# Routing of most tokens moved ahead of the last dense product, and the order of weight loads changed, in a fused attention and mixture-of-experts kernel

**Profile.** The page is one execution under the profiler, slowest core; times in us unless marked ns, Lnnn a source line. Parts: engine busy times, 40 slices in busy tenths (PEclk is TensorE's granted clock), DMA queues, the critical chain, the costliest instruction groups (busy, mean ns, idle before and its releaser), DMA issues.

```text
span 1319.5 us, 24153 instructions
## 1 busy us (share of the span) xinstructions
PE 1207.2 (91%) x8520; PEld 1074.2 (81%) x8520; DVE 903.5 (68%) x1991; ACT 708.9 (54%) x1472; POOL 651.9 (49%) x609
## 2 busy tenths in 40 slices
PE   4566799899999899999989999999956999998998
PEld 3455699899799799879979988989845888887886
DVE  5999999889798798888979888800453233444500
ACT  4767776566677567667656666632102433333432
POOL 3656654344445344445534443422306577877833
PEclk8877899899999999999989999999967999999999
DMA  4322121411231221122132022024325144443200
GB/s 123 86 71 49 47 60 32 110 31 25 72 91 28 71 71 35 42 71 67 24 85 69 15 63 66 22 73 168 109 87 183 33 170 172 164 142 124 96 18 11
DMA packets 151283, 101.46 MB, mean 77 GB/s; under 512 B 81597, under 2 KB 130749, under 8 KB 151168
## 3 DMA queue, kind: packets, MB, share of 16 engines
q1 hardware_dynamic: 144544, 83.93, 22.0%
q0 software_dynamic: 4000, 11.28, 2.5%
q10 hardware_dynamic: 2624, 4.72, 1.0%
HBM read 90.46 MB, written 11.27 MB: 77 GB/s over the span
## 4 chain that ended last, share of the span: by engine, by line
PE 82%; DMA 3%; DVE 2%; SPq 1%; issue 1%; ACT 0%; POOL 0%; ACTq 0%; POOLq 0%; DVEq 0%
PE mB L1164 23%; PE mB L1177 13%; PE sB L1306 7%; PE sB L1210 7%; PE mB L1306 7%; PE oB L1233 6%; PE tB L1265 6%; PE mB L1311 3%; PE sB L1311 3%; DMA wo<-in_moe_w_out_dram 2%; PE tB L1339 2%; PE mB L1186 1%; PE tB L1127 1%; PE oB L1249 1%; PE oB L1298 1%; DVE e_lo L835 1%
## 5 line engine op out<-in xcount | busy, mean ns | idle before, releaser
L618 POOL TENSOR_TENSOR score<-score,under 128x576 f32<-128x576 f32 x144 | 185.3, 1287 | 255.2 <-ACT under L1016 255.0
L787 DVE MAX8 top<-work 128x8 f32<-128x576 f32 x432 | 304.3, 746 | 0.0
L1164 PE MATMUL mB<-x_hi,w_hi 128*128 128x256 f32 (+1 forms) x768 | 234.0, 305 | 0.0
L1164 PE MATMUL mB<-x_lo,w_hi 128*128 128x256 f32 (+1 forms) x768 | 227.2, 296 | 0.0
L1164 PE MATMUL mB<-x_hi,w_lo 128*128 128x256 f32 (+1 forms) x768 | 227.2, 296 | 0.0
L1177 PE MATMUL mB<-hT,wo 128*128 128x256 f32 (+1 forms) x768 | 201.8, 417 | 13.8 <-DMA wo<-in_moe_w_out_dram 13.8
L799 DVE MATCH_REPLACE8 work<-top,work 128x576 f32<-128x576 f32 x288 | 211.9, 744 | 0.0
L834 DVE CAST e_hi<-e_raw 128x4096 fp32r<-128x4096 f32 x16 | 47.1, 2943 | 210.6 <-SPq L584 125.9
L1177 PEld LDWEIGHTS mB<-hT,wo 128*128 128x128 f32 x768 | 146.9, 197 | 52.8 <-issue 15.6
L787 DVE MAX8 top<-score 128x8 f32<-128x576 f32 x144 | 106.1, 752 | 89.4 <-ACT score L999 89.4
L999 ACT COPY score<-sB 128x576 f32<-128x576 f32 x144 | 91.9, 638 | 115.6 <-PE sB L1210 115.4
(11 more groups left out here) (144 smaller groups left out, 2444.2 us busy)
## 6 DMA issues: line engine op xcount, KB each, us to landing
e_raw<-in_moe_w_dram SPq DMA_DIRECT2D x16, 2048.0 KB, 11.9
wo<-in_moe_w_out_dram SPq DMA_DIRECT2D x32, 768.0 KB, 5.1
vsb<-in_v_dram SPq DMA_DIRECT2D x64, 128.0 KB, 2.6
kraw<-in_k_dram SPq DMA_DIRECT2D x32, 128.0 KB, 2.5
qraw<-in_q_dram SPq DMA_DIRECT2D x64, 64.0 KB, 2.1
rows_dram<-yrow ACTq DMA_DIRECT2D x16, 256.0 KB, 2.0
hT<-in_moe_w_a_dram SPq DMA_DIRECT2D x12, 256.0 KB, 3.0
hT<-in_moe_w_b_dram SPq DMA_DIRECT2D x12, 256.0 KB, 2.6
```

Source lines behind the costliest of these rows:

```text
L618: pool.tensor_tensor(score[:, m % RING, 0:S], score[:, m % RING, 0:S], under[:, :], ALU.subtract).then_inc(masked, 1)
L787: ins = dve.max(best8, src)
L1164: ins = pe.matmul(bank[:, 0:size], ww[:, w, kk, at], x[:, kk, 0:size], start=n == 0, stop=n == 3 * KD - 1)
```

**Old kernel.**

- time, median of 3: 1323.11 us
- profiled execution: its time, its span: 1321.26 us, 1319.5 us
- TensorE matmul busy: 1207.2 us, 91% of the span
- VectorE, ScalarE, GpSimd busy: 903.5, 708.9, 651.9 us
- mean granted TensorE clock: 0.957 of full speed
- chain that ended last: PE; DMA; DVE: 82%; 3%; 2%

**Task.**

```python
scores = scale * q @ k.T                      # (4, 8, 576, 576), float32
kth = np.partition(scores, -32, axis=-1)[..., -32:-31]
attn = softmax(where(scores >= kth, scores, -1e9))
x = (attn @ v).transpose(0, 2, 1, 3).reshape(2304, 512)
x = ((x @ w_a) * (x @ w_b)) @ w_out           # 512 -> 1536 -> 512
logits = x @ w_gate                           # 8 experts
expert_idx = argmax(logits); gate_w = softmax(logits)[expert_idx]
for e in range(8):
    out[mask_e] = gate_w * (relu(x[mask_e] @ w1[e]) @ w2[e])   # 512 -> 1024 -> 512
```

**Patch.**

1. In SP's queue the `wo` loads of a slot are issued ahead of its q, k and v loads.
2. The logits and rows of the last three of the 20 tiles leave the dense plan. Their logits are summed part by part as each `y` part is copied, and the copies of their rows use three places in place of one.
3. The other 17 tiles are routed while the last chunk's dense layer runs on TensorE: VectorE chooses their expert, TensorE counts them in a slot of that stretch (`early_counts`), and VectorE makes their ranks and one-hot rows. The first expert's weights are split in two parts around it.
4. The ranks of the last three tiles are summed on TensorE on top of the counts of the 17 (`early_base`, `late_rank`). Tile numbers stay multiples of 128, rounded by adding a large constant.
5. The sums with the one-hot matrices are parted: tokens first (in F32R, 26 columns), then gates (high and low parts, 52 columns). The gather waits for the tokens' list and the source rows. `is_row` lies elsewhere, no longer under `xg`.
6. GpSimd makes its constant tables at slot 7 of the last round. The turn of the second gathered tile stands behind the first tile's first product.

```diff
 SP, batch(g), slot s:
+                    if g > 0:
+                        if s in (5, 6):
+                            load_wo(g - 1, 0, s - 3)
+                        if s in (8, 9):
+                            load_wo(g - 1, 1, s - 8)
+                        if s in (23, 25):
+                            load_wo(g - 1, 1, s // 2 - 9 if s == 23 else 3)
+                    if g < B and s in (28, 30):
+                        load_wo(g, 0, s // 2 - 14)
                     if g < B:
...
-                    if g > 0:
-                        if s in (5, 6):
-                            load_wo(g - 1, 0, s - 3)
...
 GpSimd:
+                    if s == X_SLOT[1] and g == B:
+                        routing_tables()
...
-            pool.wait_ge(index_ready, 2)
+            pool.wait_ge(row_ready, 1)
             pool.wait_ge(rows_out, 16 * RT)
 VectorE:
+            copied(dve, ("logits", 0, POSTS[0] - 1), B)
+            choose(logit3, early)
+            dve.sem_inc(onehot_early, 1)
...
+            made(dve, ("b", 1, KF - 1), B)
+            dve.wait_ge(ew_in, 32)
+            split_part(0, 0, W1_SIZE)
+            dve.wait_ge(counts_done, 1)
...
+            step(dve.tensor_copy(base[:, :], running_e[:, :, EARLY - 1]))
+            dve.sem_inc(base_ready, 1)
...
+            rows_within(early)
+            split_part(0, W1_SIZE, W2_SIZE)
+            dve.sem_inc(w_ready, 1)
+            dve.wait_ge(late_logits, 1)
+            choose(logits, late)
+            dve.sem_inc(onehot_late, 1)
+            step(dve.tensor_tensor(shifted[:, late, :], logits, wide(best[:, late], LATE), ALU.subtract))
             dve.sem_inc(shifted_ready, 1)
+            dve.wait_ge(ranks_done, 1)
...
+            for r in range(0, RT, R_GROUP):
+                g = slice(r, r + R_GROUP)
+                step(dve.tensor_tensor(is_tile[:, g, :], place128..., over_tiles(slot128[:, g]), ALU.is_equal))
+                step(dve.tensor_tensor(of_token[:, g, :], is_tile[:, g, :], over_tiles(token[:, g]), ALU.mult))
+                dve.sem_inc(of_token_ready, 1)
             dve.wait_ge(exp_ready, 1)
...
+            step(dve.tensor_copy(gate_hi[:, :], gate[:, :]))
+            dve.wait_ge(tokens_done, 1)
+            step(dve.tensor_copy(from_row[:, :], tB[:, 512:512 + MT]))
+            dve.sem_inc(row_ready, 1)
+            step(dve.tensor_tensor(gate_lo[:, :], gate[:, :], gate_hi[:, :].bitcast(F32), ALU.subtract))
...
+            dve.sem_inc(of_gate_ready, 1)
 TensorE:
+                    if g == B:
+                        if s == COUNTS_AT:
+                            early_counts()
+                        if s == BASE_AT:
+                            early_base()
+                        if s - 1 in Y_END[:KD - 1]:
+                            late_logit(Y_END.index(s - 1))
...
+            late_logit(KD - 1)
+            late_turn(0)
+            late_turn(1)
+            pe.wait_ge(onehot_late, 1)
...
+            late_turn(2)
             for r in range(RT):
                 if r % R_GROUP == 0:
-                    pe.wait_ge(is_ready, 3 * (r // R_GROUP + 1))
-                ins = pe.matmul(mB[:, 2, 0:2 * MT], is_row[:, r, :], of_tile[:, r, :],
+                    pe.wait_ge(of_token_ready, r // R_GROUP + 1)
+                ins = pe.matmul(tB[:, 512:512 + MTP], is_row[valid(r), r, :], of_token[valid(r), r, :],
                                 start=r == 0, stop=r == RT - 1)
+            ins.then_inc(tokens_done, 1)
+            pe.wait_ge(of_gate_ready, 1)
+            for r in range(RT):
+                ins = pe.matmul(tB[:, 0:2 * MTP], is_row[valid(r), r, :], of_gate[valid(r), r, :, :]...,
+                                start=r == 0, stop=r == RT - 1)
+            ins.then_inc(gates_done, 1)
             turn_x(0)
-            turn_x(1)
```

More of the change, by code:

```diff
@@ L31 @@
 STEEP = 2.0 ** 80
+TO_128 = 1.5 * 2.0 ** 30
 LAG_EXP, LAG_REC, LAG_TURN, LAG_V, LAG_X = 4, 4, 5, 6, 8
@@ L107, in program @@
     RT = B * sum(POSTS)
+    LATE = POSTS[1]
+    EARLY = RT - LATE
     TP = P
@@ L110, in program @@
     MT = N // P + E - 1
-    R_GROUP = RT // 4
+    MTP = MT + MT % 2
+    R_GROUP = RT // 2
     assert D == 64 and H * D == DM and 2 * REST == P and MAIN == 4 and PAIRS == 4
@@ L204, in program @@
         xgT_lo = sb("xgT_lo", [P, 2, DM], F32R)
+        with ExitStack() as routing:
+            is_row = routing.enter_context(nc.sbuf_tensor("is_row", [TP, RT, P], F32R))
         h = sb("h", [P, F1])
@@ L214, in program @@
         ones = sb("ones", [TP, TP])
-        count = sb("count", [TP, P])
+        down = sb("down", [TP, P])
+        place128 = sb("place128", [TP, MTP])
         token = sb("token", [TP, RT])
@@ L221, in program @@
         gate = sb("gate", [TP, RT])
+        gate_hi = sb("gate_hi", [TP, RT], F32R)
+        gate_lo = sb("gate_lo", [TP, RT])
+        first8 = sb("first8", [TP, RT])
         onehot = sb("onehot", [TP, RT, E])
[L223 to L228, removed]
+        running = sb("running", [TP, EARLY, E])
+        picked = sb("picked", [TP, RT, E])
+        total_e = sb("total_e", [TP, E, EARLY])
+        running_e = sb("running_e", [TP, E, EARLY])
+        onward = sb("onward", [TP, E, EARLY])
+        base = sb("base", [TP, E])
+        rounded = sb("rounded", [TP, E])
+        filled = sb("filled", [TP, 1 + E])
         tile_end = sb("tile_end", [TP, E])
         tile_start = sb("tile_start", [TP, E])
+        start_f = sb("start_f", [1, E])
         start_i = sb("start_i", [1, E], I32)
@@ L234, in program @@
         expert_i = sb("expert_i", [1, MT], I32)
[L235 to L241, removed]
+        rank = sb("rank", [TP, RT])
+        near = sb("near", [TP, RT])
+        floor128 = sb("floor128", [TP, RT])
+        minus_within = sb("minus_within", [TP, RT])
+        slot128 = sb("slot128", [TP, RT])
+        is_tile = sb("is_tile", [TP, RT, MTP])
+        of_token = sb("of_token", [TP, RT, MTP], F32R)
+        of_gate = sb("of_gate", [TP, RT, 2, MTP], F32R)
+        gate_sb = sb("gate_sb", [P, MT])
         from_row = sb("from_row", [P, MT], U32)
@@ L402, in dense_units, with at_end @@
         def dense_units(g, s):
-            return [u for u in PLAN[s] if (0 <= g < B if young(u) else 0 < g <= B)]
+            return [u for u in PLAN[s] if (0 <= g < B if young(u) else 0 < g <= B) and not at_end(u, g)]
+        def at_end(u, g):
+            return g == B and u[0] in ("post", "logits", "rows") and u[1] == 1
         def of_batch(u, g):
@@ L416, in uses_of @@
             if g == B:
-                return [u for u in order if u not in first], len(first) + (g - 1) * len(order)
+                rest = [u for u in order if u not in first and not at_end(u, g)]
+                return rest, len(first) + (g - 1) * len(order)
             return order, (g - 1) * len(order) + len(first)
@@ L437, in bank_of @@
             return USES.index(use) % 3
-        def short(ap, form, **sizes):
-            ap = ap.rearrange(form, i=sum(POSTS), **sizes)
-            return ap[REST:P, :, sum(POSTS) - 1:sum(POSTS)]
+        Y_END = [next(s for s in range(SLOTS) if any(u[:3] == ("y", 1, d) and u[4] == KF for u in PLAN[s]))
+                 for d in range(KD)]
+        COUNTS_AT = next(s for s in range(SLOTS) if ("post", 0, POSTS[0] - 1) in PLAN[s]) + 3
+        BASE_AT = Y_END[KD - 2]
+        AT_TAIL = slice(REST, P)
         X_SLOT = (BEGIN[PAIRS] + LAG_X, LAG_X - 1)
-        INITS = 13
+        INITS = 12
         block = ctx.enter_context(nc.Block())
@@ L647, in lower_x, with routing_tables @@
                                    x_hi[:, :, 0:SIZES[c]].bitcast(F32), ALU.subtract).then_inc(x_low, 1)
+            def routing_tables():
+                pool.wait_ge(x_high, 2 * B)
+                pool.wait_ge(x_low, 2 * B)
+                pool.iota(rank8[:, :], pattern=[[-1, E]], base=E, channel_multiplier=0,
+                          allow_small_or_imprecise_dtypes=True).then_inc(pool_set, 1)
+                pool.memset(ones[:, :], 1.0).then_inc(pool_set, 1)
+                pool.memset(before[:, :], 0.0).then_inc(ident_steps, 1)
+                pool.wait_ge(ident_steps, 2)
+                pool.affine_select(out=before[:, :], in_=before[:, :], compare_op=ALU.is_ge, fill=1.0, base=0,
+                                   pattern=[[-1, TP]], channel_multiplier=1).then_inc(pool_set, 1)
+                pool.iota(down[:, :], pattern=[[-1, P]], base=0, channel_multiplier=0,
+                          allow_small_or_imprecise_dtypes=True).then_inc(pool_set, 1)
+                pool.iota(place128[:, :], pattern=[[P, MTP]], base=0, channel_multiplier=0,
+                          allow_small_or_imprecise_dtypes=True).then_inc(pool_set, 1)
+                pool.iota(token[:, :], pattern=[[S, B], [P, sum(POSTS)]], base=1, channel_multiplier=1,
+                          allow_small_or_imprecise_dtypes=True).then_inc(ident_steps, 1)
+                pool.wait_ge(ident_steps, 3)
```

(207 more changed lines are left out.)

50 lines of the change are left out of this document (14 added, 36 removed).

**Estimate beforehand.** TensorE was taken to bound the kernel in both places where the change acts. 11 to 12 us from the output weights' stops and net 14 us at the end made 26 us together: 1297 us, range 1288 to 1309.

**Effect.** New time over old: 0.9772, so faster.

The changed kernel takes 1293.47 us (median of 4 runs, 1292.85 to 1294.14) against 1323.01 us of the kernel before on the same chip: 29.5 us less, a ratio of 0.9772 with a 95% interval of 0.976 to 0.9783. Its profiled execution took 1293.98 us with a span of 1291.8 us.

The account below looks back on a forecast made before the run.

Parts of the forecast that it names:

- the order of the loads: TensorE's five stops for the output weights in the batches: weights issued first land before they are wanted; 11 to 12 us of 13.8 gained.
- the routing: Kernel's end, last dense product to first expert product: 18.4 us gained, about 4.5 us more TensorE work in the dense stretch; net 14.
- the gate sums: After the last dense product, ahead of the turn on TensorE: about 5 us, ending slightly after the gather's landing.
- the landing: After the last dense product, the end of the gather: 6 us from the list through the gather to this point.
- the tile matrices and the token sums: After the last dense product, ahead of the gather: tile matrices 1.9 us, the rest of the token sums 3 us.
- The last logits: First term after the last dense product, ahead of the choice: 1.1 us.
- choice, ranks and places: After the last logits, ahead of the tile matrices: choice 1.1 us, ranks 1.8, places 3.2.
- turn and copy: Last term before the first expert product, behind the gate sums: 1.7 us.
- Counts, base and three parts of the late logits: Work added to TensorE inside the last dense stretch: about 4.5 us more, set against the gain at the end.
- The way to the other side: Query and value loads queued behind the output weights' waits, 5 us late at eight places: 40 us lost, near 1337 us; held unlikely.

**Why the prediction was right in its total, and where its terms were off.**

The forecast was 1297 us, 26 us less, and the kernel took 1293.5 us, 29.5 less. Mechanism and direction were right. That the total came so close is partly luck: the order of the loads gave some 8 us more than forecast, the routing some 4 us less, and these two errors partly cancelled.

**The main cause, and the term that was mis-sized.** Most of the gain comes from issuing the output weights ahead of the q, k and v loads in the one queue: done alone, it took the kernel from 1323.05 to 1302.85 us, 20.2 us. The forecast had given it 11 to 12, by taking TensorE's 13.8 us of idle time in front of the product and deducting some because VectorE is busy as well. Both halves of that were off. Nothing was to be deducted: in the trace after, TensorE is busy for all 645 us between 215 and 860 us, so it alone bounds this stretch, and all of the idle time came back. And the idle time was only part of the price: behind each of the three long stops (3.8 to 4.0 us) TensorE's granted clock was 0.50 to 0.56 for about 3.5 us, at or near its lower level, and sixteen passes took 5.2 to 6.6 us for 3.46, 7.5 us in all. 13.8 and 7.5 make the 21.3 us by which the last chunk starts earlier in the trace. A run that left the weights as late as they were, but kept TensorE multiplying during the wait, showed a clock of 1.00 behind it and gained 6.1 us. Behind the two short stops, of 1.1 us each, the clock was 1.00.

The Trainium skill, "TensorE: Matmul & The Clock Gate", section "HAM oscillation — how this bites in real kernels", says that waiting for a transfer can drop TensorE's clock, so that the next piece of work starts slow. The traces here agree, with the 0.50 to 0.56 behind the three long stops.

**The routing.** The forecast gave it 14 us net; with it alone the kernel took 9.9 us less. The gap between the last dense product and the first expert product was to shrink by 18.4 us, from 39.9 to 21.5, and shrank by 16.5, to 23.4 us. (The terms that the forecast wrote out add up to 19.8 us; the 1.7 us up to 21.5 are the gate sums ending "slightly after the landing", to which it gave no figure.) Of the 1.9 us that the gap is longer, 1.3 are the tile matrices and the token sums: 4.9 us were counted, and from the first matrix at 951.22 us to the end of the sums at 957.40 it took 6.2. Halving the passes from 40 to 20 was taken to halve 8.79 us to about 4.4, but the 20 passes for the tokens took 5.18 us. The 20 for the gates, which stand ahead of the turn of the first gathered tile on TensorE, took 5.35 where about 5 were counted. The last logits took 1.4 us for 1.1, as the third part ran there as well; choice, ranks and places together took 6.0 us for 6.1, and turn and copy 2.0 for 1.7.

**The work put under the dense product.** Counts, base and three parts of the late logits were to cost 4.5 us of TensorE's time there. The stretch did grow by 4.5 us, from 70.6 to 75.2, but not by these terms: the counts took 2.6, the base 0.33 and two parts of the logits 0.57 each, 4.1 in all; the third part ran only behind the last dense product, and the dense products themselves took 0.5 us more, being parted by this work. That the term came out to the tenth is luck.

**What was not counted.** The forecast put at nothing what happens behind the first expert product, and there some of the gain came back: 5.5 us in the whole change, 3.6 with the routing alone, which is more than the gap fell short. The first tile took 12.5 us for 10.3. Its first 16 passes took 6.76 us for 5.46, at a granted clock of 0.55 for 0.70, and 0.9 us more lie between the end of its relu and the second tile's product, most of it idle time of TensorE just ahead of that product (1.11 us for 0.37), for which the profile shows no wait. Another 3.3 us went behind TensorE's stop of 3.40 us for an expert's weights at the 17th tile: 2.6 because the clock behind it was 0.57 for 1.00, and 0.7 two tiles further on. With only the loads moved, and with only the routing changed, 2.3 us were lost there each time, so this loss can't be put down to either; its cause stays open.

**The way to the other side**, that the queue would hold back q and v loads behind waiting weights, did not occur: in the trace after, TensorE has no idle time from 215 to 860 us.

**What to carry to other kernels.**

In a queue that issues in order, put first the load whose wait ends first; here the same few issues moved up were worth 20 us, twice the rebuilt routing. Price a stop of the engine that bounds a stage by its idle time and by the slower work behind it: compare the duration of the same instruction behind a stop and elsewhere, and read the granted clock of just those microseconds, since the mean over the kernel (0.957 to 0.967) hides it. And before deducting for a second busy engine, see whether the first one shows any idle time other than the one being removed.

**What the runs showed of the hardware that was not expected.**

Passes are not all of one price at the same clock. At a granted clock of 0.50 the 40 float32 passes of 50 columns of the kernel before took 0.22 us each (8.79 us), and the 20 F32R passes after took 0.26 us each with 26 columns and 0.27 with 52 (5.18 and 5.35 us). Among these, 26 or 52 columns hardly make a difference; the median weight load of all three groups lasts 333 ns. Halving the passes brought 41%, not half.

The same stop of 3.40 us was followed by a granted clock of 1.00, 0.70 or 0.57 in kernels whose work around it is the same, and the 1.1 us stops by 1.00. With the order of the loads alone the clock was 0.99 for the first 1.2 us behind the stop and 0.50 for the 3.4 us after them: it fell when TensorE was already at work again. Comparing single profiled executions can therefore show 2 to 3 us that can't be put down to one edit.
